# Packed attention with two MLPs: the stores of the attention weights and packed values move from SyncE's queue to ScalarE's

### What does this kernel compute?

```python
def _attn_ref(q, k, v, p):
    scale = 1.0 / np.sqrt(q.shape[-1])
    def sm_attn(qq, kk, vv):
        s = scale * np.matmul(qq, kk.transpose(0, 1, 3, 2))
        s = s - np.max(s, axis=-1, keepdims=True)
        a = np.exp(s)
        a = a / (np.sum(a, axis=-1, keepdims=True) + 1e-09)
        return np.matmul(a, vv)
    p_packed = sm_attn(p, k, v)
    out = sm_attn(q, p_packed, p_packed)
    return out

def _moe_ref(x, w_gate, w_val, w_out, rms_g):
    rms = np.sqrt(np.mean(x * x, axis=-1, keepdims=True) + 1e-06)
    xn = x / rms * rms_g
    g = xn @ w_gate
    silu = g * (1.0 / (1.0 + np.exp(-g)))
    val = xn @ w_val
    return silu * val @ w_out

def _moe2_ref(x, w_in, w_out):
    h = x @ w_in
    g = h * (1.0 / (1.0 + np.exp(-1.702 * h)))
    return g @ w_out
```

### Which lines change?

The attention's stores of `pk_diag` (four of 16 KB each per batch) and `aT` (one of 576 KB) are issued by ScalarE into its own queue. `aT` of batch b is stored behind the copy of `pkT` of b+1, `pk_diag` of b+1 behind the two first exponentials of b+2. The stores of `pkg` and all loads stay with SyncE.

```diff
@@ block.sync
-        def store_pk(b):
-            sp.wait_ge(diag_done, b + 1)
-            for h in range(4):
-                rows = slice(NP * h, NP * h + NP)
-                sp.dma_start(pkd[b, rows, :, :], pk_diag[rows, :, D * h:D * h + D]).then_inc(s.pk_stored, 16)
-
...
         load_kp(2)
-        store_pk(0)
         store_pkg(0)
...
                 load_v(b + 2)
-            if ahead >= 1:
-                store_pk(b + 1)
             if ahead >= 3:
                 sp.wait_ge(s1_done, NQ * b + 3 * NQ)
                 load_kp(b + 3)
...
                 store_pkg(b + 1)
-            sp.wait_ge(aT_done, NT2 * b + 2 * NT2)
-            sp.dma_start(aTd[b, :, :, :], aT[:, :, :]).then_inc(s.a_stored, 16)
-
@@ block.scalar
+        def store_pk(b):
+            act.wait_ge(diag_done, b + 1)
+            for h in range(4):
+                rows = slice(NP * h, NP * h + NP)
+                act.dma_start(pkd[b, rows, :, :], pk_diag[rows, :, D * h:D * h + D]).then_inc(s.pk_stored, 16)
+
+        def store_aT(b):
+            act.wait_ge(aT_done, NT2 * b + 2 * NT2)
+            act.dma_start(aTd[b, :, :, :], aT[:, :, :]).then_inc(s.a_stored, 16)
...
             if ahead >= 1:
                 front_pkT(b + 1)
+            store_aT(b)
             if ahead >= 2:
                 front_exp(b + 2, 0)
                 front_exp(b + 2, 1)
+            if ahead >= 1:
+                store_pk(b + 1)
...
         front_pkT(0, first=True)
+        store_pk(0)
         front_exp(1, 0)
```

### What did one profiled run look like?

One profiled execution on the slowest core, in us unless ns is written; L12 is line 12 of the kernel. 1 busy time (PEld: TensorE's weight loads), 2 busy tenths in 40 slices (PEclk: granted clock), 3 DMA queues, 4 the chain that ended last, 5 costly groups with the idle time before them and its releaser, 6 DMA issues. The chain is left out here.

```text
span 1637.4 us, 26068 instructions
## 1 busy us (share of the span) xinstructions
PE 1600.7 (98%) x10080; PEld 1366.4 (83%) x10080; DVE 554.1 (34%) x1032; ACT 582.2 (36%) x1155; POOL 511.1 (31%) x518
## 2 busy tenths in 40 slices
PE   7887999999999999999999999999999999999999
PEld 5665989898989889898988888888888888888887
DVE  4765454545444444444421212112121212121211
ACT  3445544444444444444443222222222222222222
POOL 1214523232332323334556222222222222222221
PEclk9998999999999999999999999999999999999999
DMA  8994100000000000011322100101010101010000
GB/s 261 314 335 162 57 23 15 19 25 22 25 15 25 22 25 22 25 47 34 96 83 65 33 20 0 51 0 51 0 51 0 51 0 51 0 51 0 26 1 26
DMA packets 61355, 87.10 MB, mean 53 GB/s; under 512 B 18562, under 2 KB 31874, under 8 KB 60546
## 3 DMA queue, kind: packets, MB, share of 16 engines
q1 hardware_dynamic: 61312, 86.53, 16.1%
q10 hardware_dynamic: 2, 0.00, 0.0%
HBM read 61.87 MB, written 24.64 MB: 53 GB/s over the span
## 5 line engine op out<-in xcount | busy, mean ns | idle before, releaser
L1030 PEld LDWEIGHTS ps<-h_part,w_rest 128*128 128x128 f32 x2304 | 313.2, 188 | 50.3 <-issue 48.3
L1160 POOL TENSOR_TENSOR h_part<-hid,h_part 128x512 fp32r<-128x512 f32 x144 | 188.5, 1309 | 530.5 <-ACT h_part L1187 530.5
L1017 PE MATMUL ps<-a_part,m_part 128*128 128x288 f32 x2304 | 338.0, 296 | 8.8 <-PEq L1302 6.6
L1030 PE MATMUL ps<-h_part,w_rest 128*128 128x288 f32 x2304 | 344.9, 299 | 0.0
L1017 PEld LDWEIGHTS ps<-a_part,m_part 128*128 128x128 f32 x2304 | 315.7, 189 | 13.8 <-issue 9.1
L1217 DVE TENSOR_TENSOR hid<-hid,ps 128x512 f32<-128x512 f32 x144 | 99.1, 688 | 612.8 <-ACT hid L1178 612.8
L899 POOL TENSOR_TENSOR h_part<-hid,h_part 128x288 fp32r<-128x288 f32 x192 | 158.7, 826 | 440.5 <-ACT h_part L938 440.4
L1178 ACT ACTIVATE hid<-ps 128x512 f32<-128x512 f32 x144 | 86.1, 598 | 427.1 <-PE ps L1248 427.1
L983 DVE TENSOR_TENSOR hid<-hid,ps 128x288 f32<-128x288 f32 x192 | 86.7, 451 | 293.4 <-ACT hid L936 293.1
L938 ACT ACTIVATE h_part<-hid 128x288 fp32r<-128x288 f32 x192 | 85.3, 444 | 207.3 <-DVE hid L986 207.3
L1256 PE MATMUL ps<-w_third,h_part 128*128 128x512 f32 x648 | 155.1, 391 | 0.8
(11 more groups left out here) (92 smaller groups left out, 1279.0 us busy)
## 6 DMA issues: line engine op xcount, KB each, us to landing
k_sb<-kT SPq DMA_DIRECT2D x16, 576.0 KB, 4.6
q_sb<-qT SPq DMA_DIRECT2D x8, 1152.0 KB, 7.0
yT<-y_out SPq DMA_DIRECT2D x16, 576.0 KB, 3.0
x_raw<-yT SPq DMA_DIRECT2D x9, 1024.0 KB, 6.9
v_sb<-v SPq DMA_DIRECT2D x8, 1024.0 KB, 8.0
stage<-w SPq DMA_DIRECT2D x32, 256.0 KB, 2.9
out<-o_out SPq DMA_DIRECT2D x8, 1024.0 KB, 4.9
w_gv<-w_gv SPq DMA_DIRECT2D x6, 1024.0 KB, 8.1
```

The source lines that it names most:

```text
L1017: last = nc.tensor.matmul(bank, s.m_part[:, c, w, Q, at:at + P], s.a_part[:, h, a, Q, 0:N], start=(Q == 0 and j == 0), stop=(Q == NQ - 1 a ...
L1030: last = nc.tensor.matmul(y_ps[:, k, 0:N], w_rest[:, f, at:at + P], h_part[:, f % R, h, 0:N], start=(f == 0 and j == 0), stop=(f == F - 1 ...
L1160: nc.gpsimd.tensor_tensor(h_part[:, f % R, 1, :], hid[:, f % R, :], h_part[:, f % R, 0, :].bitcast(F32), ALU.subtract).then_inc(h_lo, 1)
```

### How fast was the old version?

| | |
|---|---|
| median of 3 runs | 1643.93 us (1640.99 to 1645.73) |
| profiled execution, its own time | 1639.17 us |
| its span | 1637.4 us |
| granted TensorE clock, mean | 0.994 |
| TensorE busy | 1600.7 us, 98% |
| ScalarE busy | 582.2 us, 36% |
| VectorE busy | 554.1 us, 34% |
| DMA, all | 87.10 MB, mean 53 GB/s |

### What was predicted before the run?

The prediction took the attention as bound by practically full DMA engines from about 30 to 120 us, the MLPs by TensorE. Sum: 1643.9 - 3 (aT store) + 1.5 (ScalarE's issue) = 1642.4 us, between 1636 and 1649.

### Faster or slower?

Change in run time: -0.31%.

| | before | after |
|---|---|---|
| median | 1643.48 us (1638.61 to 1649.54, 20 runs) | 1638.73 us (1635.26 to 1641.26, 20 runs) |
| profiled execution, its own time | 1639.17 us | 1639.35 us |
| its span | 1637.4 us | 1637.6 us |
| granted TensorE clock, mean | 0.994 | 0.994 |

The ratio is 0.9969, with a 95% interval of 0.9960 to 0.9977: 4.8 us faster. The two profiled executions don't show this as a difference of spans: that of before happens to lie 4.3 us under its median, that of after 0.6 us over.

A forecast was written before the change was run, and what follows sets the result against it.

The forecast's parts named there:

- into engines that are full: nothing: In the attention, SyncE spared 3 us of issue per batch starts keys about 1.5 us sooner; full DMA engines, gain nothing.
- The term of the aT store: In the attention: ScalarE's 15.6 us aT-store wait loses some 7 us, most returning as waits for q; 3 us kept.
- The term of ScalarE's issue: Per attention batch, five stores issued by ScalarE delay its next exponential about 1 us, costing 1 to 2 us in all.
- The strongest way to the other side: In the attention, bandwidth holds each batch in place and the late exponential adds to all seven steps: 7 us, giving 1651.

### Why the prediction held, and where its terms were wrong

The prediction was 1642.4 us with a range of 1636 to 1649, most likely no change beyond 0.3%. The measured 1638.7 us is in the range, but a forecast gain of 1.5 us became 4.8, just past 0.3%, to which the prediction gave a chance of 0.25. The main cause is one that the prediction had named and priced at nothing, and the term that it counted on paid little; that the number still fell in the range is in part the luck of a wide range.

**The cause: SyncE's issue time ahead of its large loads.** The four stores of packed values take SyncE 3.0 us of issue per batch, and they stood ahead of the load of a later batch's keys, in the engine that issues all loads in order. The prediction had the keys 1.5 us sooner without them, and 1.4 us was measured. With only these stores moved to ScalarE the kernel took 1637.7 us against 1643.9 (0.9966), the whole gain. With only the store of the attention weights (`aT`) moved it took 1643.7 (0.9995), none. With everything moved and eight stores of 64 bytes per batch added to SyncE, 3.4 us of issue, the ratio was 0.9988; with four stores of 16 KB added, 1.9 us of issue, it was 0.9970. In every kernel at or below 0.9978 the keys are issued 1.4 us after the start of the scores that free their buffer, as soon as they may be. In the others the keys come 2.8 to 3.4 us after it or, with the four stores issued behind the keys, the q that follows is late (0.9989). The intervals of 0.9970 and 0.9988 overlap, so the step between 1.9 and 3.4 us rests on the twelve runs of each, timed in the same rounds (medians 1639.3 and 1641.9 us, means 1639.8 and 1642.5), and on the delays in the traces. One rival is left for a part of the gain: the stores' small packets in the queue of the loads. The added stores that cost nothing made 128 packets of 512 bytes per batch and not the 256 of 256 bytes, so this was not tested in full; more than half of the gain went with 512 bytes per batch, by the medians. The Trainium skill's page "DMA: Bandwidth & Descriptors", section "Issuing engines are not separate DMA queues", says that starting transfers from several engines saves only the sequencer's time to start them, usually little beside the transfer; the experiments agree with the first half, since the large store on a queue of its own won nothing (0.9995), and here the little, 3.0 us in a batch of 14, was what counted.

**The step that failed: "into engines that are full: nothing".** The prediction took a DMA share of about 1 as a sign that an earlier issue can't help. It read that from one window, 90 to 100 us, with a share of 1.06 and 381 GB/s. From 30 to 120 us the share was 0.98 before and 0.98 after, but the rate rose from 325 to 335 GB/s in the profiled executions; a share near 1 didn't mean that no more could be moved, and 325 was itself below the 381 of the best window. The term was priced at 0 us; with these stores alone moved it measured 5.6 us (ratio 0.9966, by its interval 3.5 to 7.6 us), ScalarE's extra issue already taken off.

**The term of the aT store: 3 us expected, 0.8 and 1.6 measured.** ScalarE had waited 15.6 us in all for the last store of `aT` to land. The prediction had counted 7 us of this as removable, expected most to come back as waits for q, and kept 3. With the store on its own queue 0.8 us was won, within the noise (0.9995, interval up to 1.0006), with a second `aT` buffer 1.6 us (0.9990, interval up to 1.0000). In both the wait was gone and TensorE still waited 7 us for q, as before. So the argument was right in that the wait had something right behind it; that the waits for q would grow is not what the traces show. One order gave the full 3 us: with the store issued ahead of the keys, still from SyncE, the ratio was 0.9982 (interval 0.9968 to 0.9995).

**The term of ScalarE's issue: 1 us a step was right, where it is paid was not.** The prediction had ScalarE's next exponential 1 us late, a cost of 1 to 2 us in the one or two steps that no transfer holds up. The first step went from 12.9 to 13.9 us, as expected. But in the changed kernel no wait for q is left in the next three steps either, and they took 13.6 us each. In each of them the exponential started 0.4 us behind the last store's issue and about 0.9 us after VectorE had its input ready. So the cost is paid there too, some 0.7 us a step (13.6 against 12.9), about 3 us over the four steps; this is an estimate from one execution of each kernel. It doesn't show as a loss, because the same steps took 14.2, 13.9 and 15.7 us before. The strongest way to the other side, 7 us added over all steps with nothing won, didn't happen.

**Late loads cost twice.** TensorE's group of 32 score matmuls takes 3.83 us at full clock. In the changed kernel it waited 1.8 us for q before the sixth batch and then took 5.46 us. With only the aT store moved the wait was 3.7 us and the group took 6.70 us; the first row is of the changed kernel, the second of that one:

```profile
90.77 5.46 PE L726 MATMUL ps<-pkT,q_sb 128*128 128x128 f32 x32 [1.78 <-DMA q_sb<-qT]
```

```profile
91.87 6.70 PE L726 MATMUL ps<-pkT,q_sb 128*128 128x128 f32 x32 [3.71 <-DMA q_sb<-qT]
```

With only the aT store moved the granted clock was 0.61 and 0.71 from 90 to 95 and 95 to 100 us, where the changed kernel had 0.66 and 1.00. Mixed values are shares of the two levels, 1.2 and 2.4 GHz. In the kernel with 1.9 us of stores added the same wait was 1.7 us and the clock stayed at 1.00, so the fall isn't certain at this size, and where it falls differs from run to run. The page "TensorE: Matmul & The Clock Gate" of the Trainium skill, section "Part 1: The HAM clock gate", has the gate lower the clock after idle time; the traces agree in that the low stretches follow TensorE's waits, as here after 1.8 and 3.7 us.

**Where in the attention the difference sits.** In the traces it is the step from the fifth to the sixth batch. Before that q SyncE issues seven more loads, which bring the first batch's results back, and whatever delays SyncE there delays q. That step took 14.3 to 16.1 us in the four kernels with the gain (0.9966 to 0.9978) and 18.1 to 19.8 us in the five without it or with a part (0.9982 to 0.9995). The first four steps took 54.7 us in the changed kernel and 54.8 with only the aT store moved, so SyncE's freed time bought nothing there beyond what ScalarE's issue cost. With the aT store ahead of the keys, where ScalarE issues no store, they took 53.0 us, which goes some way to explain its 0.9982 in spite of late keys. These are single executions, and that of the kernel before, with 14.6 us in this step, was 4.3 us faster than its median, so it can't show what that kernel does there as a rule.

**What stays open.** How the 4.8 us divide between the early batches and the sixth. Issuing the sixth batch's q ahead of the seven loads left no wait before it and made the kernel slower (1.0013), since the seventh then waited 5.1 us for q and ScalarE 8.2 us for the aT store. Also open is why the fifth step is just as long with the aT store ahead of the keys (18.6 us) as in kernels that gained less.

### What carries over to other kernels?

Look at the queue of the issuing engine, not only at the DMA engines: when a load goes out later than the semaphore that frees its buffer allows, and small transfers are being issued in between, moving those to an engine with slack can be worth more than removing the longest wait in the list. Up to the slack (here 1.9 to 2.5 us per batch between the packed values and the scores) such issues cost nothing that was seen, above it they delay every load behind them. The engine that takes them over pays as well, here some 0.7 us a step, and a profile's row may name another engine for that wait. Look first at the place where the most issues stand ahead of a load that is waited for. Undo the parts one by one before believing which part paid: here the part with the 15.6 us wait paid nothing.

### What did the runs show of the hardware?

An issue's cost depends on the shape of the transfer: stores of 64 bytes took SyncE 0.29 to 0.45 us each, stores of 16 KB with 512 contiguous bytes in each row 0.48 us (1.90 us for four), and stores of 16 KB in two pieces of 256 bytes per row 0.74 us from SyncE (2.97 us for four) and 0.72 us from ScalarE (2.17 us for three). With the DMA engines' share at 0.98 from 30 to 120 us in two kernels, they moved 325 GB/s in one and 335 in the other. The group of 32 equal matmuls took 3.83 us at the clock's upper level and 5.46 to 6.70 us where it had fallen for a part of it.
